# Attention weights and two MLPs on one core: score products, column sums and table load put in another order at the start

**Profile.** One profiled execution on the slowest core, in us unless ns is written; L12 is line 12 of the kernel. 1 busy time (PEld: TensorE's weight loads), 2 busy tenths in 40 slices (PEclk: granted clock), 3 DMA queues, 4 the chain that ended last, 5 costly groups with the idle time before them and its releaser, 6 DMA issues.

```text
span 1047.2 us, 12519 instructions
## 1 busy us (share of the span) xinstructions
PE 1040.5 (99%) x4602; PEld 863.7 (82%) x4602; DVE 894.5 (85%) x1456; ACT 545.2 (52%) x924; POOL 45.5 (4%) x65
## 2 busy tenths in 40 slices
PE   9999999999999999999999999999999999999998
PEld 8878888888888888888888888888888888888886
DVE  4899989889888989888888888889888888888785
ACT  6776666565666656556554434344344434434333
POOL 4221100000000000000000000000000000000000
PEclk9999999999999999999999999999999999999999
DMA  9710021130230220224453010001002002000001
GB/s 367 274 31 21 21 99 46 61 125 36 71 105 30 96 85 40 95 76 143 153 170 95 1 40 40 1 20 59 1 1 79 1 1 79 1 1 35 5 1 40
DMA packets 30157, 69.26 MB, mean 66 GB/s; under 512 B 2960, under 2 KB 11408, under 8 KB 30096
## 3 DMA queue, kind: packets, MB, share of 16 engines
q1 hardware_dynamic: 29520, 66.89, 17.9%
q10 hardware_dynamic: 576, 1.57, 0.4%
HBM read 44.58 MB, written 23.87 MB: 65 GB/s over the span
## 4 chain that ended last, share of the span: by engine, by line
PE 94%; DMA 2%; SPq 2%; DVE 1%; ACT 0%; issue 0%; DVEq 0%
PE ps L520 31%; PE ps L522 31%; PE ps L521 31%; DMA k_sb<-in_k 2%; SPq L336 1%; SPq L338 1%; PE ps L505 0%; PE ps L489 0%; DVE s_f L926 0%; DVE ps L858 0%; ACT sq L673 0%; PE ps L533 0%; PE ps L542 0%; PE ps L537 0%; DVE w_lo L915 0%
## 5 line engine op out<-in xcount | busy, mean ns | idle before, releaser
L772 ACT ACTIVATE g_hi<-u 128x502 fp32r<-128x502 f32 x384 | 239.5, 624 | 314.8 <-DVE u L972 174.9
L520 PE MATMUL ps<-g_hi,wo_hi 128*128 128x502 f32 x768 | 298.8, 389 | 0.7 <-DVE g_lo L847 0.7
L522 PE MATMUL ps<-g_hi,wo_lo 128*128 128x502 f32 x768 | 298.6, 389 | 0.0
L521 PE MATMUL ps<-g_lo,wo_hi 128*128 128x502 f32 x768 | 298.6, 389 | 0.0
L847 DVE TENSOR_TENSOR g_lo<-u,g_hi 128x502 fp32r<-128x502 f32 x384 | 260.1, 677 | 12.7 <-ACT g_hi L772 7.6
L520 PE MATMUL ps<-x_hi,w_hi 128*128 128x502 f32 x672 | 261.4, 389 | 0.4 <-DVE w_lo L915 0.4
L522 PE MATMUL ps<-x_hi,w_lo 128*128 128x502 f32 x672 | 261.2, 389 | 0.0
L521 PE MATMUL ps<-x_lo,w_hi 128*128 128x502 f32 x672 | 261.2, 389 | 0.0
L520 PEld LDWEIGHTS ps<-g_hi,wo_hi 128*128 128x128 f32 x768 | 144.3, 188 | 31.2 <-DVE g_lo L847 1.6
L522 PEld LDWEIGHTS ps<-g_hi,wo_lo 128*128 128x128 f32 x768 | 144.3, 188 | 29.8
L521 PEld LDWEIGHTS ps<-g_lo,wo_hi 128*128 128x128 f32 x768 | 144.3, 188 | 29.6
(11 more groups left out here) (98 smaller groups left out, 703.3 us busy)
## 6 DMA issues: line engine op xcount, KB each, us to landing
x_raw<-in_v SPq DMA_DIRECT2D x12, 502.0 KB, 4.9
y_dram<-y_sb SPq DMA_DIRECT2D x12, 502.0 KB, 2.8
x_raw<-y_dram SPq DMA_DIRECT2D x12, 502.0 KB, 3.7
out_y<-y_sb SPq DMA_DIRECT2D x12, 502.0 KB, 2.8
q_sb<-in_q SPq DMA_DIRECT2D x10, 512.0 KB, 14.2
k_sb<-in_k SPq DMA_DIRECT2D x8, 512.0 KB, 16.2
wo_raw<-in_w_out SPq DMA_DIRECT2D x16, 256.0 KB, 2.8
w_dram<-w_hi SPq DMA_DIRECT2D x8, 448.0 KB, 3.7
```

Of the source, the lines that this page charges most:

```text
L520: nc.tensor.matmul(dst, w_hi, m_hi, start=first, stop=False, skip_group_check=True)
L521: nc.tensor.matmul(dst, w_hi, m_lo, start=False, stop=False, skip_group_check=True)
L522: return nc.tensor.matmul(dst, w_lo, m_hi, start=False, stop=final, skip_group_check=True)
L772: nc.scalar.activation(g_hi[i][:, :], u[:, i, 0:TB], ACT.Copy).then_inc(g_hi_ready[i], 1)
```

**Old kernel.**

| | before |
|---|---|
| time, median of 3 (lowest to highest) | 1049.12 us (1048.85 to 1049.24) |
| time of the profiled execution | 1049.12 us |
| its span in the profile | 1047.2 us |
| TensorE busy | 1040.5 us (99%) |
| VectorE busy | 894.5 us (85%) |
| ScalarE busy | 545.2 us (52%) |
| GpSimd busy | 45.5 us (4%) |
| granted TensorE clock | 1.00 |
| TensorE busy from 62.00 us to the end | 980.2 of 985.2 us |

**Computes.**

```python
def _attn_ref(q, k, v, tau):                     # q, k, v: 1 x 6016 x 256
    qn = q / (np.linalg.norm(q, axis=1, keepdims=True) + 1e-06)
    kn = k / (np.linalg.norm(k, axis=1, keepdims=True) + 1e-06)
    s = kn.transpose(0, 2, 1) @ qn / tau         # 256 x 256
    s = s - s.max(-1, keepdims=True)
    a = np.exp(s)
    a /= a.sum(-1, keepdims=True) + 1e-09
    return (v @ a).astype(np.float32)

def _moe_ref(x, w_in, w_out):                    # w_in 256 x 2048, w_out 2048 x 256
    h = x @ w_in
    return ((h * np.clip(h + 3.0, 0.0, 6.0) / 6.0) @ w_out).astype(np.float32)

def _moe2_ref(x, w_in, w_out):
    r = np.maximum(x @ w_in, 0.0)
    return ((r * r) @ w_out).astype(np.float32)

# out = _moe2_ref(_moe_ref(_attn_ref(q, k, v, tau), w_in, w_out), w2_in, w2_out)
```

**Patch.** q and k are loaded in 17 pieces, and the first one or two at each end are smaller. Only the first two rows are squared straight into PSUM, into two accumulators, and every add takes two rows, so that the merge of four accumulators into two falls away. The column sums are taken at row 42. For the last six rows TensorE does only the first half's products; the second half's six follow behind, with the first half's turn between the fifth and the sixth, in place of seven dummy products (and two in place of three stand behind the turn). ScalarE loads the square root's tables at the very start. 1/tau is not formed: -tau is multiplied into the norms before the reciprocal. One piece of w_in on GpSimd no longer waits for the row sums, and three small tiles lie elsewhere, since the late products still read k.

```diff
-QK_CHUNKS = [2, 2] + [4] * 10 + [2, 1]
-ACT_CHUNKS = 4
-FIRST_CHUNKS = 2
-X_AFTER = 4
+QK_CHUNKS = [2, 2, 2, 2, 4, 4, 2] + [4] * 5 + [2, 2, 2, 2, 1]
+ACT_CHUNKS = 5
+FIRST_CHUNKS = 1
+X_AFTER = 6
 SQ = 4
-SUMS_AT = 43
-WARM_START, WARM_SOFTMAX, WARM_TURN = 8, 7, 3
+SUMS_AT = 42
+LATE_ROWS, TURN_AFTER = 6, 5
+WARM_START, WARM_TURN = 8, 2
...
+        adds_before = [0]
+        for _, n, _ in sq_groups:
+            adds_before.append(adds_before[-1] + 2 * -(-n // 2))
...
             pool.wait_ge(kscale_ready, 1)
             low_wi(2, 2)
+            low_wi(1, 3)
             pool.wait_ge(row_ready, 1)
-            low_wi(1, 3)
             low_wi(3, 4)
...
+            def score(r, m):
+                ins = nc.tensor.matmul(ps[:, SC + m, 0:C], k_sb[:, r, m * P:(m + 1) * P], q_sb[:, r, :],
+                                       start=(r == 0), stop=(r == RG - 1))
+                if r == RG - 1:
+                    ins.then_inc(scores_done, 1)
...
-                    for m in range(CT):
-                        last = nc.tensor.matmul(ps[:, SC + m, 0:C], k_sb[:, r, m * P:(m + 1) * P], q_sb[:, r, :],
-                                                start=(r == 0), stop=(r == RG - 1))
-                        if r == RG - 1:
-                            last.then_inc(scores_done, 1)
+
+                    for m in range(CT if r < RG - LATE_ROWS else 1):
+                        score(r, m)
                 r0 += n
-            keep_warm(WARM_SOFTMAX)
...
-            turn(0)
+            for n, r in enumerate(range(RG - LATE_ROWS, RG)):
+                if n == TURN_AFTER:
+                    turn(0)
+                score(r, 1)
             keep_warm(WARM_TURN)
             fold(0, 0)
             turn(1)
...
+            act.wait_ge(const_ready, 1)
+            nc.scalar.activation(warm[:, :], ones[:, 0:1], ACT.Sqrt)
...
-                        act.wait_ge(summed, 2 * (n - 2) + i + 1)
+                        act.wait_ge(summed, adds_before[n - 1] - 1 + i)
...
-                for i in range(2):
-
-                    cols = slice(i * C, (i + 1) * C)
-                    at = ps[:, SUM + 2:SUM + 4, cols] if n == NSQ - 2 else ps[:, SUM:SUM + cnt, cols]
-                    dve.wait_ge(squares, 2 * n + i + 1)
-                    if n >= 1:
-                        dve.wait_ge(summed, 2 * (n - 1) + i + 1)
-                    nc.vector.tensor_tensor(acc[:, :, cols] if n == NSQ - 2 else at, at, sq[:, n % 2, 0:cnt, i, :],
-                                            ALU.add).then_inc(summed, 1)
-
-            dve.wait_ge(summed, 2 * NSQ)
-            link(nc.vector.tensor_tensor(acc[:, :, :], ps[:, SUM:SUM + 2, :], acc[:, :, :], ALU.add))
+                for r0 in range(0, cnt, 2):
+                    for i in range(2):
+                        at = adds_before[n] + r0 + i
+                        cols = slice(i * C, (i + 1) * C)
+                        if r0 == 0:
+                            dve.wait_ge(squares, 2 * n + i + 1)
+
+                        if at >= 2:
+                            dve.wait_ge(summed, at - 1)
+                        if n == NSQ - 1:
+                            ins = nc.vector.tensor_tensor(acc[:, 0, cols], acc[:, 0, cols], sq[:, n % 2, 0, i, :], ALU.add)
+                        else:
+
+                            two = ps[:, SUM:SUM + 2, cols]
+                            ins = nc.vector.tensor_tensor(acc[:, :, cols] if n == NSQ - 2 else two, two,
+                                                          sq[:, n % 2, r0:r0 + 2, i, :], ALU.add)
+                        ins.then_inc(summed, 1)
+
+            dve.wait_ge(summed, adds_before[NSQ])
             nc.vector.tensor_tensor(acc[:, 0, :], acc[:, 0, :], acc[:, 1, :], ALU.add).then_inc(folded, 1)
...
-            link(nc.vector.reciprocal(rtau[:, :], tau_sb[:, :]))
-            link(nc.vector.tensor_scalar(rtau[:, :], rtau[:, :], -1.0, None, ALU.mult))
+            link(nc.vector.tensor_scalar(rtau[:, :], tau_sb[:, :], -1.0, None, ALU.mult))
             dve.wait_ge(roots, 1)
-            link(nc.vector.tensor_scalar(norms[:, :], norms[:, :], 1e-6, None, ALU.add))
-            link(nc.vector.reciprocal(norms[:, :], norms[:, :]))
-            nc.vector.tensor_scalar(kscale[:, :], norms[:, C:C + CT], rtau[:, :], None, ALU.mult).then_inc(kscale_ready, 1)
+            nc.vector.tensor_scalar(norms[:, 0:C], norms[:, 0:C], 1e-6, None, ALU.add)
+            link(nc.vector.tensor_scalar(norms[:, C:C + CT], norms[:, C:C + CT], 1e-6, rtau[:, :], ALU.add, ALU.mult))
+            nc.vector.reciprocal(norms[:, :], norms[:, :]).then_inc(kscale_ready, 1)
```

More of the change, by code:

```diff
@@ L48, in attention_mlp_mlp @@
     FH = F // 2
-    assert sum(QK_CHUNKS) == RG and sum(QK_CHUNKS[:FIRST_CHUNKS]) == SQ and CT == 2 and v.shape[0] == NBLK and NBLK % 2 == 0 and NWI == 4 and PAIRS == 8
+    assert sum(QK_CHUNKS) == RG and sum(QK_CHUNKS[:FIRST_CHUNKS]) == 2 and CT == 2 and v.shape[0] == NBLK and NBLK % 2 == 0 and NWI == 4 and PAIRS == 8
     with ExitStack() as ctx:
@@ L82, in attention_mlp_mlp @@
         k_sb = in_w("k_sb", [P, RG, C], F32, RG * C * 4)
-        s_sb = in_w("s_sb", [P, CT, C], F32, W_BYTES)
-        aT_hi = in_w("aT_hi", [P, CT, CT, P], F32R, W_BYTES + 2 * KB)
-        aT_lo = in_w("aT_lo", [P, CT, CT, P], F32R, W_BYTES + 4 * KB)
         norms = in_w("norms", [P, C + CT], F32, W_BYTES + 6 * KB)
@@ L115, in attention_mlp_mlp @@
         wi_raw = in_t("wi_raw", [P, CT, F], F32, 0)
+        aT_lo = in_x("aT_lo", [P, CT, CT, P], F32R, 2 * SET - 2 * KB)
+        aT_hi = in_t("aT_hi", [P, CT, CT, P], F32R, 16 * TILE)
+        s_sb = in_t("s_sb", [P, CT, C], F32, 17 * TILE)
         wi_hi = [in_t(f"wi_hi{n}", [P, CT, 512], F32R, (16 + 4 * at) * KB) for n, at in enumerate((2, 0, 3, 1))]
@@ L134, in attention_mlp_mlp @@
         rtau = sb("rtau", [P, 1], F32)
-        kscale = sb("kscale", [P, CT], F32)
         top = sb("top", [P, CT], F32)
@@ L260, in attention_mlp_mlp @@
         NSQ = len(sq_groups)
-        assert max(QK_CHUNKS) <= SQ == 4 and QK_CHUNKS[-2] == 2
+        assert max(QK_CHUNKS) <= SQ == 4 and QK_CHUNKS[-2:] == [2, 1]
+        adds_before = [0]
+        for _, n, _ in sq_groups:
+            adds_before.append(adds_before[-1] + 2 * -(-n // 2))
         block = ctx.enter_context(nc.Block())
@@ L878, in _ @@
                 link(nc.vector.scalar_tensor_tensor(out=s_sb[:, m, :], in0=ps[:, SC + m, 0:C],
-                                                    scalar=kscale[:, m:m + 1], in1=norms[:, 0:C],
+                                                    scalar=norms[:, C + m:C + m + 1], in1=norms[:, 0:C],
                                                     op0=ALU.mult, op1=ALU.mult))
```

**Effect.** Change in run time: -0.16%.

| | before | after |
|---|---|---|
| time, median (lowest to highest, 22 runs each) | 1048.85 us (1048.52 to 1049.52) | 1047.24 us (1046.88 to 1047.68) |
| ratio after / before, 95% interval | | 0.9984 [0.9978, 0.9990] |
| span of the profiled execution, its own time | 1047.2 us, 1049.12 us | 1045.3 us, 1047.09 us |

The account below looks back on a forecast made before the run. TensorE bounds up to 47.8 us, then the first half's softmax, and TensorE again from 62 us. Earlier sums carried through to the first fold copy save 1.25 us (0.12%): 1047.8 us, range 1046.7 to 1048.9.

Parts of the forecast that it names:

- The merge falls away and the finer adds bring little more: sums at 42.05: Column sums before the softmax: dropping VectorE's 1.23 us merge lets TensorE take them about 1.15 us earlier, near 42.05.
- Scaling of the first half from 45.9, exponentials done at 47.45, last late product done at 48.3: First half's softmax: scaling from 45.9 instead of 47.5, five late score products filling TensorE's time, turn and last product by 48.3.
- The first half's scores cost nothing any more, and the second half is what counts: second turn (transpose) at 50.35, first copy at 51.05: Second half up to the fold: second turn at 50.35 instead of 51.6, first copy out at 51.05 instead of 52.28.
- Behind it the chain of ScalarE and VectorE is unchanged: After the first copy out of the fold: the ACT and DVE chain keeps its length, with no further gain claimed.
- The strongest other way: Rival at the start: VectorE falls behind, sums no earlier, turn delays second half; about 1049.8 us, no separate chance given.

**Why the prediction was right, and which of its terms was too small.**

The main cause of the 1.61 us: TensorE can take the column sums of squares 1.23 us earlier (41.96 instead of 43.19 us), since the merge of four accumulators, 1.23 us on VectorE, has gone. Early tables and the late products of the second half let this through to the first copy out of the fold, which starts 1.38 us earlier. Behind it GpSimd, with its pieces of w_in in a new order, no longer stops VectorE's subtraction of the first piece of w_out, 0.47 us more at the S1 product, the fourth of the loop's first step. From that product to the end of the span it is 985.6 to 985.8 us in every trace of this case, so the shift stays: 1.85 us in the two traces, 1.61 us between the medians.

The prediction was 1.25 us saved, 1047.8 in a range from 1046.7 to 1048.9; measured were 1.61 us and 1047.24. Its starting point, the median of three runs, was 0.27 us above the median of 22. The range alone tests little: with any one of the four parts put back the time was still inside it (1048.03 to 1048.54). What bears the prediction out are its marks in the trace:

- *The merge falls away and the finer adds bring little more: sums at 42.05.* Right, 41.96. With the old pieces and accumulators put back alone the sums came at 42.99, and all behind them 1.05 us later; the median rose by 0.92 us to 1048.16.
- *Scaling of the first half from 45.9, exponentials done at 47.45, last late product done at 48.3.* Right: 45.76, 47.33 and 48.26. The prediction did not name or price the early load of the root's tables, on which this step rests: without it the time is 1048.03, 0.79 us more, since a load of 1.28 us stands behind the w_in copies, which end near 42.5 us. While the sums came at 43.2 that load was hidden.
- *The first half's scores cost nothing any more, and the second half is what counts: second turn (transpose) at 50.35, first copy at 51.05.* Right: 50.20 and 50.90. With the last six rows' products in pairs again, and the seven dummy products back, the first scaling waits 1.35 us for its score, and the time is 1048.07.
- *Behind it the chain of ScalarE and VectorE is unchanged.* This step failed, and it is the larger part of what the sum lacked: 1.85 us in the traces against 1.25, of which 0.47 here and the rest in small errors up to the first copy (between the medians the sum was 0.36 us too small). The prediction gave the new order of GpSimd's pieces no term at all. But in the trace before, one line gave it away: a subtraction of 128x512 with two SBUF inputs took 1.35 us, where its equals take 0.68, and it ended 0.56 us behind GpSimd's last piece. From the first copy to the S1 product it is 9.32 us before and 8.85 after; with only GpSimd's order moved in the kernel before it is 8.85 too, and with only that order put back in the kernel after it is 10.08, the subtraction takes 2.10 us, and the time is 1048.54, 1.30 us more. The term, set at zero, measured 0.47 us from the state of before.
- *The strongest other way: no earlier sums, and the turn between the scores delays the second half, 1049.8.* The sums did come earlier. The new order alone, with late sums, does make the kernel slower in the median, 1049.45 against 1048.90, but not by a later fold as I had it (the first copy stood at 52.16 against 52.28): the row sums came later, and so GpSimd's pieces, behind which the subtraction took 2.08 us instead of 0.68. The interval of that comparison holds no change too, so the size is less sure than the trace's order of events.

On some instructions VectorE waits for the end of GpSimd's instruction, and the two do not share at reduced speed: the long subtraction ended 0.54 to 0.56 us behind GpSimd's last piece in all three traces in which the two met, however early it had started, and GpSimd's pieces stayed at 2.4 us each. The Trainium skill, page "SBUF — State Buffer", section "Who interferes with whom", says so: the pair of ports they share is an exclusive lock, which whoever issues first holds for the whole instruction; a VectorE instruction with two SBUF inputs contends with a GpSimd instruction that reads SBUF, and so may a tensor_scalar in a two-port mode, while one with at most one SBUF input outside those modes does not contend. The traces agree: with GpSimd's order put back alone the subtraction with two SBUF inputs took 2.10 us, and its neighbour with one input in PSUM 0.74; with the new order of products alone in the kernel before the subtraction took 2.08. Whether a small add on 128x2 elements, which waited as well, was in such a mode no run here shows.

The parts do not add up: undone one at a time, GpSimd's order, the early tables, the two accumulators and the order of the products cost 1.30, 0.79, 0.92 and 0.83 us, 3.84 us together, where the whole change brought 1.61. (Counted from the kernel before in the same session each cost is 0.05 to 0.11 us less.) They are gates on the same few microseconds, and any one left shut holds back four to eight tenths of the gain. Not tried were the early sums alone and the early tables alone in the kernel before; that the sums alone would bring little is an inference from the kernel with the products in pairs, where only 0.25 us were left at the first copy. Nor was the small change to the scale (-tau into the norms before the reciprocal) tried alone: by the traces the way from the root's end to the scale is 2.33 us (43.40 to 45.73) and was 2.47 (44.65 to 47.12), so 0.14 us at most.

**What to carry to other kernels.**

An engine off the chain of waits can still sit in it: look for instructions that take longer than their equals (here 1.35 us where fifteen others took 0.68), and whether they end just behind another engine's. In the trace such a wait counts as busy time of the instruction that waits: no idle time stands before it. Where a start-up chain has several gates of about the same time, price the change as a whole on the timeline of before, mark by mark: of the two parts that were tried alone here, GpSimd's order brought 0.45 us and the order of the products was 0.55 us slower, both by the medians only. Put a helper's work where the engine that it excludes waits anyway.

**What the runs showed of the hardware.**

- VectorE waits for the whole rest of GpSimd's instruction, however small its own is: in the kernel before with only GpSimd's order moved, an add on 128x2 elements that takes 0.17 us alone took 1.38, ending 0.03 us behind GpSimd's subtraction of 128x1024; in the kernel after the same add took 0.63. GpSimd's own pieces kept their 2.4 us.
- The load of the root's tables takes 1.28 us on ScalarE with nothing beside it: without the early load it began 0.03 us behind the copy before it and the root 0.01 us behind its end. The Trainium skill, page "ScalarE: Activation LUTs", section "What ACT_TABLE_LOAD costs", gives about 1.283 us for it, which agrees, and another 1.38 us for a drain, which this stretch does not show.
- The time at which a piece of q or k lands varies from one execution to the next: in the kernel before TensorE did not wait for k, and with GpSimd's order alone moved, which does not touch that part, it waited 0.9 us in the profiled execution, so that the sums came 0.47 us later (43.66) although the last merge had ended 0.26 us earlier.
